# Two matrix products of a gated layer: from 64-row halves of the array to all 128 rows

## The diff under test

Every matmul takes 128 rows. The fill of a tile is five passes of 512 columns with all rows, where before a tile had ten matmuls of 64 rows, two of them of 256 columns. The second product of a tile has four sets, of one 384-column and one 192-column matmul with all rows, where before it had eight sets of 64 rows. A tile's product comes four slots after its fill (LAG), and pass n of tile m stands before set n of tile m-4, with the fifth pass behind the last set. ScalarE and VectorE work tile by tile: relu or gate of tile m, then the split of tile m-1, and the evacuation stands behind both in slot 3 of the next half. Transposes take 128 rows as well.

```diff
-DUOS = ROUND // 2
-HALF_DUOS = SLOTS // 2
-TRANSPOSE_DUO = GROUP_SLOTS.index(TA) // 2
-FIRST_DUO = 2
-SHIFT_AT, EXP_AT, SUM_AT, SCALE_AT = 2, 3, 4, 5
-ROWS = [slice(0, DB), slice(DB, P)]
+LAG = 4
+STEPS = range(LAG, LAG + ROUND)
+SHIFT_AT, EXP_AT, SUM_AT, SCALE_AT = 5, 7, 9, 11
+EVACUATE_AT = LAG - 1
...
-def parts_after(d, second_fill):
...
...
-    def duo(q, d, last=False):
-        if d == HALF_DUOS + 1:
+    def step(q, m, last=False):
+        if not skipped(m, last):
+            half, what = slot(m)
+            if is_tile(m):
+                relu(q, m)
+            else:
+                act.wait_ge(s.transposed, transposes_done(q, m))
+                (x_hi_a if what == TA else x_hi_b)(1 - half, t.work[m % BANKS])
+        if m > 0 and is_tile(m - 1) and not skipped(m - 1, last):
+            g_hi(q, m - 1)
+        if m == SLOTS + EVACUATE_AT:
             evacuate(q, 0)
-        if d == DUOS + 1:
+        if m == ROUND + EVACUATE_AT:
             evacuate(q, 1)
-        if skipped(2 * d, last):
...
+        if m == EXP_AT and not last:
             softmax_exp(q + 1)
...
-    def duo(q, d, last=False):
-        if d == HALF_DUOS + 1:
+    def step(q, m, last=False):
+        if not skipped(m, last):
+            half, what = slot(m)
+            if is_tile(m):
+                gate(q, m)
+            else:
+                dve.wait_ge(s.xt_hi_ready, inputs_split(q, m))
+                (x_lo_a if what == TA else x_lo_b)(1 - half, t.work[m % BANKS])
+        if m > 0 and is_tile(m - 1) and not skipped(m - 1, last):
+            g_lo(q, m - 1)
+        if m == SLOTS + EVACUATE_AT:
             evacuate(q, 0)
-        if d == DUOS + 1:
+        if m == ROUND + EVACUATE_AT:
             evacuate(q, 1)
-        if skipped(2 * d, last):
...
         if last:
             return
-        if d == SHIFT_AT:
+        if m == SHIFT_AT:
             softmax_shift(q + 1)
-        if d == SUM_AT:
+        if m == SUM_AT:
             softmax_sum(q + 1)
-        if d == SCALE_AT:
+        if m == SCALE_AT:
             dve.wait_ge(s.attn_ready, 4 * q + 2)
             softmax_scale(q + 1)
...
-    def transpose_columns(half, banks, columns):
-
-
-        for i in columns:
-            src = t.attn_a[:, half, i * P:(i + 1) * P] if i < GT else t.attn_b[:, half, (i - GT) * P:(i - GT + 1) * P]
-            for r in range(2):
-                rows = ROWS[r]
-                ins = nc.tensor.transpose(banks[r][:, i * DB:(i + 1) * DB], src[rows, :], t.ident[rows, rows])
+    def transpose(src, bank):
+        for i in range(src.shape[1] // P):
+            ins = nc.tensor.transpose(bank[:, i * P:(i + 1) * P], src[:, i * P:(i + 1) * P], t.ident[:])
         ins.then_inc(s.transposed, 1)
 
-    def products(m, r):
+    def products(m):
 
         half, j = slot(m)
-        bank = t.work[m % BANKS]
-        rows = ROWS[r]
         cols = slice(j * P, (j + 1) * P)
-        hi_b = bank.rearrange("p (i o c) -> p i o c", o=2, c=P)[:, :, r, :]
-        return [(bank[:], t.w_in[rows, 0, 0, cols], t.xt_a[rows, half, 0, :]),
-                (bank[:], t.w_in[rows, 0, 0, cols], t.xt_a[rows, half, 1, :]),
-                (bank[:], t.w_in[rows, 1, 0, cols], t.xt_a[rows, half, 0, :]),
-                (bank[:], t.w_in[rows, 0, 1, cols], t.xt_b[rows, half, :]),
-                (hi_b, t.w_in[rows, 1, 1, cols], block_b(t, half, r, r))]
-
-    def bank_free(q, m, last=False):
+        return [(t.w_in[:, 0, 0, cols], t.xt_a[:, half, 0, :]),
+                (t.w_in[:, 1, 0, cols], t.xt_a[:, half, 0, :]),
+                (t.w_in[:, 0, 0, cols], t.xt_a[:, half, 1, :]),
+                (t.w_in[:, 0, 1, cols], t.xt_b[:, half, :]),
+                (t.w_in[:, 1, 1, cols], t.xt_b[:, half, :])]
+
+    def bank_free(q, m, last):
 
         if skipped(m, last):
             return
-        if is_tile(m):
+        if m < 0 or is_tile(m):
             pe.wait_ge(s.g_lo_ready, tiles_done(q, m))
         else:
             pe.wait_ge(s.xt_lo_ready, inputs_split(q, m))
 
-    def fill_first(q, d, last=False):
...
+    def fill(q, m):
+        half, what = slot(m)
+        bank = t.work[m % BANKS]
+        if what == TA:
+            pe.wait_ge(s.attn_ready, 4 * q + 2 * (m // SLOTS) + 2)
+            transpose(t.attn_a[:, 1 - half, :], bank)
+        elif what == TB:
+            transpose(t.attn_b[:, 1 - half, :], bank)
+        else:
+            for i in range(5):
+                fill_pass(m, i)
+
+    def fill_pass(m, i):
+        weights, inputs = products(m)[i]
+        ins = nc.tensor.matmul(t.work[m % BANKS][:], weights, inputs, start=(i == 0), stop=(i == 4))
+        if i == 4:
+            ins.then_inc(s.filled[m % 2], 1)
+
+    def first_fill():
+
+        waits = [(s.xt_hi_ready, 1), (s.w_in_lo, 1), (s.xt_lo_ready, 1), (s.xt_lo_ready, 3), None]
+        for i, (weights, inputs) in enumerate(products(0)):
+            if waits[i] is not None:
+                pe.wait_ge(*waits[i])
+            ins = nc.tensor.matmul(t.work[0][:], weights, inputs, start=(i == 0), stop=(i == 4))
+        ins.then_inc(s.filled[0], 1)
+
+    def multiply(q, m, first, filling):
+        j = slot(m)[1]
+        pe.wait_ge(s.g_lo_ready, tiles_done(q, m))
+        for n in range(GT):
+            if filling is not None:
+                fill_pass(filling, n)
+            if j == 0 and not (first and m == 0):
+                pe.wait_ge(s.out_staged, GT * 2 * q + GT * (m // SLOTS - 1) + n + 1)
+            nc.tensor.matmul(t.sums[n][:, 0:2 * D], t.g_hi[:, m % G_SLOTS, n * P:(n + 1) * P],
+                             t.w_out[:, j, :], start=(j == 0), stop=False)
+            ins = nc.tensor.matmul(t.sums[n][:, D:2 * D], t.g_lo[:, m % G_SLOTS, n * P:(n + 1) * P],
+                                   t.w_out[:, j, 0:D], start=False, stop=(j == TILES - 1))
+            if j == TILES - 1:
                 ins.then_inc(s.sums_ready, 1)
-            elif i == len(order) - 1:
...
+        if filling is not None:
+            fill_pass(filling, GT)
+
+    def step(q, m, first=False, last=False):
+        if not skipped(m, last):
+            if not first or m >= BANKS:
+                bank_free(q, m - BANKS, last)
+            if not (is_tile(m) and is_tile(m - LAG)):
+                fill(q, m)
+        if is_tile(m - LAG):
+            multiply(q, m - LAG, first, m if is_tile(m) and not skipped(m, last) else None)
 
     pe.wait_ge(s.ident_ready, 1)
 
     for _ in range(WARM_PAIRS):
-        for r in range(2):
-            nc.tensor.matmul(t.sums[2 + r][:, 0:P], t.ident[ROWS[r], :], t.ident[ROWS[r], :], start=True, stop=True)
+        nc.tensor.matmul(t.sums[2][:, 0:P], t.ident[:], t.ident[:], start=True, stop=True)
     for k in range(K):
         pe.wait_ge(s.tap_ready, k + 1)
         transpose_tap(k)
     pe.sem_inc(s.transposed, 2)
-    first_fill(0)
...
+    first_fill()
+    for m in range(1, LAG):
+        fill(0, m)
+    for m in STEPS:
         for g in range(1, GROUPS):
-            if slot(2 * d)[1] == g * EARLY and d < HALF_DUOS:
+            if m < SLOTS and slot(m)[1] == g * EARLY:
                 pe.wait_ge(s.w_in_lo, g + 1)
-            if d == 2 * g + 1:
+        for g in range(GROUPS):
+            if m - LAG < SLOTS and slot(m - LAG)[1] == g * EARLY:
                 pe.wait_ge(s.w_out_lo, g + 1)
-        duo(0, d)
+        step(0, m, first=True)
     with nc.Fori(1, PAIRS - 1, engines=[mybir.EngineType.PE], hint_back_edge=True) as q:
-        for d in range(FIRST_DUO + 1, FIRST_DUO + 1 + DUOS):
-            duo(q, d)
-    for d in range(FIRST_DUO + 1, DUOS + 2):
-        duo(PAIRS - 1, d, last=True)
+        for m in STEPS:
+            step(q, m)
+    for m in STEPS:
+        step(PAIRS - 1, m, last=True)
```

More of the change, by code:

```diff
@@ L94, in tiles_done, with banks_filled, transposes_done @@
     return 2 * TILES * q + sum(is_tile(i) for i in range(m + 1))
[L97 to L104, removed]
+def banks_filled(q, m):
+    return 2 * TILES // 2 * q + sum(is_tile(i) and i % 2 == m % 2 for i in range(m + 1))
+def transposes_done(q, m):
+    return 2 + 4 * q + sum(not is_tile(i) for i in range(m + 1))
 def inputs_split(q, m):
-    return 3 * transposes_done(q, m // 2)
-def banks_of(t, d):
-    return t.work_all[:, 2 * d % BANKS * N:(2 * d % BANKS + 2) * N]
+    a = sum(slot(i)[1] == TA for i in range(m + 1))
+    b = sum(slot(i)[1] == TB for i in range(m + 1))
+    return 3 * (1 + 2 * q) + a + 2 * b
 def x_loads(q):
@@ L146, in pairs_of @@
     return bank[odd * DB:(odd + 1) * DB, 0:N // 2].rearrange("p (i c) -> p i c", c=P)
[L149 to L157, removed]
-def first_b(t, odd):
[L161 to L170, removed]
+def first_b(t, odd):
+    cols = t.sums[0][odd * DB:(odd + 1) * DB, :].rearrange("p (i o c) -> p i o c", o=2, c=P)
+    return cols[:, :, odd, :]
 def across_taps(ap):
@@ L306, in evacuate @@
         for n in range(GT):
-            if n % 2 == 0:
-                act.wait_ge(s.sums_ready, GT // 2 * (2 * q + half) + n // 2 + 1)
```

(129 more changed lines are left out.)

57 lines of the change are left out of this document (17 added, 40 removed).

## The computation

```python
w = weight_gen - np.max(weight_gen, axis=-1, keepdims=True)
w = np.exp(w)
w = w / (np.sum(w, axis=-1, keepdims=True) + 1e-09)
...
out = np.einsum('bshk,bskhg->bshg', w, x_unf)
...
h = x @ w_in                      # 192 -> 2048
relu6 = np.clip(h + 3.0, 0.0, 6.0)
g = h * relu6 / 6.0
return (g @ w_out).astype(np.float32)   # 2048 -> 192
```

## Where the time went without the edit

| | |
|---|---|
| median of 3 runs | 1182.51 us (1180.69 to 1183.68) |
| span of the profiled execution | 1175.9 us |
| PE busy | 1159.9 us, 99% |
| weight loads (PEld) busy | 1079.6 us, 92% |
| DVE / ACT / POOL busy | 814.3 / 662.4 / 676.1 us |
| granted TensorE clock, 30 to 1150 us | 1.00 |
| chain that ended last | PE 95%, DVE 2%, DMA 1%, ACT 1% |
| waits of PE on `g_lo`, all of them | 4.9 us |

### Profiler output for the unedited kernel

One profiled execution on the slowest core, in us unless ns is written; L12 is line 12 of the kernel. 1 busy time (PEld: TensorE's weight loads), 2 busy tenths in 40 slices (PEclk: granted clock), 3 DMA queues, 4 the chain that ended last, 5 costly groups with the idle time before them and its releaser, 6 DMA issues.

```text
span 1175.9 us, 33885 instructions
## 1 busy us (share of the span) xinstructions
PE 1159.9 (99%) x13860; PEld 1079.6 (92%) x13860; DVE 814.3 (69%) x1359; ACT 662.4 (56%) x1273; POOL 676.1 (57%) x441
## 2 busy tenths in 40 slices
PE   7999999999999999999999999999999999999998
PEld 6899999999999999999999999999999999999997
DVE  7867667676766767767677676767667677676664
ACT  4555555565555555555555555555555565556554
POOL 5791864909459193672928639095590936829200
PEclk9999999999999999999999999999999999999999
DMA  6101010010100101010010100101001010100000
GB/s 188 48 23 62 23 62 0 21 60 21 60 0 30 52 21 60 21 47 13 21 60 21 49 11 21 60 21 60 0 21 60 21 60 18 48 16 13 14 14 15
DMA packets 12230, 42.32 MB, mean 36 GB/s; under 512 B 1199, under 2 KB 5295, under 8 KB 10283
## 3 DMA queue, kind: packets, MB, share of 16 engines
q1 hardware_dynamic: 12203, 41.93, 10.1%
HBM read 29.34 MB, written 12.58 MB: 36 GB/s over the span
## 4 chain that ended last, share of the span: by engine, by line
PE 95%; DVE 2%; DMA 1%; ACT 1%; SPq 1%; issue 0%; DVEq 0%; ACTq 0%
PE sums L580 33%; PE work L544 16%; PE sums L583 15%; PE work L558 13%; PE work L559 9%; PE work L545 7%; DMA w_in_raw<-moe_w_in_dram 1%; PE work L509 1%; DVE g_lo L391 1%; DVE w_in L438 0%; ACT g_hi L296 0%; DVE work L386 0%; DVE w_out L444 0%; DVE w_exp L366 0%; ACT w_in L333 0%
## 5 line engine op out<-in xcount | busy, mean ns | idle before, releaser
L580 PE MATMUL sums<-w_out,g_hi 64*128 64x384 f32 x4096 | 630.5, 354 | 5.1 <-DVE g_lo L391 4.5
L583 PE MATMUL sums<-w_out,g_lo 64*128 64x192 f32 x4096 | 537.3, 247 | 0.0
L386 DVE SCALAR_TENSOR_TENSOR work<-relu,work 128x512 f32<-128x512 f32 x512 | 331.3, 693 | 264.1 <-ACT relu L291 263.1
L291 ACT ACTIVATE relu<-work 128x512 f32<-128x512 f32 x512 | 279.3, 601 | 342.7 <-PE work L559 339.5
L580 PEld LDWEIGHTS sums<-w_out,g_hi 64*128 64x128 f32 x4096 | 413.0, 184 | 24.7 <-issue 3.1
L583 PEld LDWEIGHTS sums<-w_out,g_lo 64*128 64x128 f32 x4096 | 418.7, 187 | 0.0
L296 ACT CAST g_hi<-work 128x512 fp32r<-128x512 f32 x512 | 301.0, 588 | 79.4 <-DVE work L386 76.8
L391 DVE TENSOR_TENSOR g_lo<-work,g_hi 128x512 fp32r<-128x512 f32 x512 | 330.4, 688 | 14.3
L198 POOL TENSOR_TENSOR pool_acc<-pool_acc,pool_prod 128x768 f32<-128x768 f32 x155 | 291.3, 1879 | 0.0
L191 POOL TENSOR_TENSOR pool_acc<-x_in,w_soft 128x768 f32<-128x768 f32 x31 | 48.8, 1576 | 416.0 <-DVE w_soft L380 404.0
L196 POOL TENSOR_TENSOR pool_prod<-x_in,w_soft 128x768 f32<-128x768 f32 x155 | 242.4, 1564 | 0.0
(11 more groups left out here) (56 smaller groups left out, 940.4 us busy)
## 6 DMA issues: line engine op xcount, KB each, us to landing
x_in<-x_dram SPq DMA_DIRECT2D x15, 1344.0 KB, 6.0
out_dram<-out_stage SPq DMA_DIRECT2D x32, 384.0 KB, 2.8
w_raw<-weight_gen_dram SPq DMA_DIRECT2D x16, 224.0 KB, 3.0
w_out_raw<-moe_w_out_dram SPq DMA_DIRECT2D x1, 1152.0 KB, 13.7
x_in<-x_dram SPq DMA_DIRECT2D x2, 384.0 KB, 5.4
w_in_raw<-moe_w_in_dram SPq DMA_DIRECT2D x1, 768.0 KB, 8.3
w_in_raw<-moe_w_in_dram SPq DMA_DIRECT2D x2, 384.0 KB, 10.3
w_out_raw<-moe_w_out_dram SPq DMA_DIRECT2D x1, 384.0 KB, 5.9
```

The costliest lines, as they stand in the source:

```text
L291: nc.scalar.activation(t.relu[:, m % 2, :], t.work[m % BANKS][:], ACT.Relu, bias=3.0).then_inc(s.relu_ready, 1)
L386: nc.vector.scalar_tensor_tensor(bank[:], t.relu[:, m % 2, :], 6.0, bank[:], ALU.min, ALU.mult).then_inc(s.gated, 1)
L580: nc.tensor.matmul(t.sums[n][:, 0:2 * D], t.g_hi[rows, m % G_SLOTS, n * P:(n + 1) * P], t.w_out[rows, j, :], start=(j == 0 and part == 0), ...
L583: ins = nc.tensor.matmul(t.sums[n][:, D:2 * D], t.g_lo[rows, m % G_SLOTS, n * P:(n + 1) * P], t.w_out[rows, j, 0:D], start=False, stop=las ...
```

## Expected

The prediction took TensorE, busy 99% of the span, to bound the kernel. It summed 1182 - 20 (pace) + 65 (wait at half changes) = 1227 us and predicted 1225 us, range 1175 to 1290.

## Measured

Slower: a run takes 13.0% more time than it did.

The changed kernel takes 1336.41 us (median of 4 runs, 1334.54 to 1336.95) for 1181.86 us of the kernel before (median of 4): a ratio of 1.130, 95% interval 1.128 to 1.132, so 154.6 us more. The forecast was 1225 us, range 1175 to 1290. The direction was right, the size was not.

A forecast was written before the change was run, and what follows sets the result against it.

The forecast's parts named there:

- The wait: At each half change, evacuation behind relu and gate of slot 3 leaves TensorE idle 2.1 us, 31 times: 65 us more.
- Both halves of the reason: At a half change, slot 3's fill ends with its step, and TensorE has one pass, 0.23 us, before needing sums back.
- granted throughout: TensorE's clock was taken as 2.4 GHz for streaming 4864 columns per tile in 2.03 us; no clock loss was priced.
- The pace: TensorE's time per tile goes from some 2.17 to 2.13 us with all rows, 20 us less over 512 tiles.
- The forecast's own upper bound: For TensorE's pace: 4864 columns at the present rows' pace need about 2.29 us per tile, 60 us more.
- The strongest way to the other side: Full-row matmuls stream at nearly 2.03 us per tile, half-change wait partly hidden: near 1160 us; chance of faster 0.15.
- The slack of a tile from fill to product: Between a tile's fill and product, two steps, over 4 us for 2 us of work, hold apart from half changes.

## Looking back

### Why the prediction was right in direction and wrong in size

**The main cause.** Of the 154.6 us, 108 come from one ordering, 71 of them as idling of TensorE and 38 as falls of its clock: in the changed kernel ScalarE and VectorE empty the sums only behind relu, gate and split of a tile whose last pass ends with the step. With the evacuation put back ahead of them, and nothing else touched, the changed kernel took 1228.0 us and not 1336.4. The other 47 us are columns, 256 more per tile: with the fifth pass cut to the columns that the kernel before has, the time was 1181.9 us, the same as before (ratio 1.001, 0.9995 to 1.002).

**The wait: right.** The forecast followed the chain relu, gate, split, first evacuation and had TensorE idle 2.1 us in each of 31 half changes, 65 us. The trace has 2.04 us, 31 times, 63.2 us. With the wait filled by throwaway matmuls, so that the clock stayed up, the late evacuation cost 1298.7 - 1228.0 = 71 us, 2.3 us each; idle time starts only at the modelled end of the last matmul, and the first one behind the wait is 0.1 us slower. Both halves of the reason were right: the same five passes in one piece, which leave more than a microsecond of work to bridge the chain, took 1225.8 us with the late evacuation still there, and in the kernel before the late evacuation alone cost 100 us, falls of the clock included.

**The clock: the term that was missing.** The sum priced the idling by its length and nothing more. At 23 of the 31 waits TensorE's granted clock went from 2.4 to 1.2 GHz, between 0.2 us before it went back to work and 1.0 us after, and this cost 1.6 us each time. With eight throwaway passes in the wait, sums just as late, the falls were gone and the kernel took 1298.7 us: the clock was worth 38 us, more than half of what the idling itself was. The forecast took the clock "granted throughout" from a kernel whose TensorE was busy for all of 1050 us between 50 and 1100 us, and carried it over to one that idles 2 us at a time.

**The pace: the step that failed most, with the wrong sign.** The forecast saw that matmuls ran slower than they stream (0.23 us for 0.213) and put part of that down to two matmuls and two loads side by side, "which goes": 2.13 us per tile, 20 us less. Nothing of it went. A tile took 2.30 us. In series that ran alone, a side-by-side pair on row halves and one matmul with all rows cost the same for every width (227.4 and 226.7 ns for 512 columns, 173.4 and 173.4 for 384), and the kernel before, given the same 512 columns in its fifth pass, took 1228.4 us, as the changed one without its wait (1228.0). What is lost over streaming belongs to the 4-byte operands. Alone they take 13 ns more than columns/2.4 GHz and no less than 112 ns, which the 192-column matmul of each set would be below; with 16-bit operands it is 2.5 ns and no floor down to 128 columns. Five passes and four sets at these prices make 2.27 us of the 2.30, for 2.03 of streaming. The forecast's own upper bound, the pace of the rows carried over to 4864 columns (60 us more), was the nearer one; the measured term is 47 us.

The sum then reads, with what was forecast in brackets: pace +47 (-20), wait +71 (+65), clock +38 (0), together 156 us for 154.6 measured. Of the 111 us between the forecast 1225 and the measured time, 67 are the pace, 38 the clock and 6 the wait. The strongest way to the other side, full-row matmuls near streaming and the wait partly hidden, did not come about in either part. The slack of a tile from fill to product held: TensorE's two waits for `g_lo`, 4.4 us together, both lie in the first 41 us, before the steady loop.

**Still open.** Why the clock fell at 23 of 31 equal waits and not at the rest; only that idling of 1.1 us never did it and 2.04 us mostly did. The length of the idling is not all: the falls at the waits that end at 642, 683 and 724 us start 0.97, 0.60 and 0.20 us after TensorE's return, the next wait has none, the one after it has its fall at 1.01 us, and so on. The moment of the wait plays a part. Also open is what the 13 ns of a 4-byte matmul are, and why they do not hold in the loop: with every 512-column pass split in two the kernel took 11 us more, where 13 ns for each added matmul make 33. With the low parts in 16 bit the kernel took 1204.7 us with passes and sets by turns and 1169.5 with the matmuls grouped by width. The trace fits this, as a 16-bit weight load isn't started early behind a 4-byte matmul, but no run takes that by itself.

### What to carry to other kernels

When TensorE's work is interleaved more finely, redo the order in which the engines behind it empty the accumulators (here `sums`). Work whose input is ready must stand ahead of work whose input comes only at the end of the step, or TensorE waits where it did not before. Price an idle stretch of TensorE twice, by its length and by the clock behind it, and check the second by filling the wait with throwaway matmuls. A loss that shows in all rows alike (here 0.23 us for a pass that streams in 0.213) is to be carried over to the new form unless a row shows that it belongs to the old one.

### What the runs showed of the hardware that was not expected

- Two 64-row matmuls side by side cost as much as one 128-row matmul of the same columns, within 1 ns and down to 128 columns (111.6 and 111.7 ns). Row halves gained only by what they leave out, here 256 columns per tile, 46 to 49 us.
- In a series alone, a 4-byte matmul costs columns/2.4 GHz plus 13 ns and at least 112 ns; with 16-bit operands it is 2.5 ns more, and 55.8 ns at 128 columns. In the kernel's loop a 4-byte pass of 512 columns behind another takes 230 ns, and splitting it in two adds 6 to 7.
- Operands of both widths by turns lose most of what 16 bit gains: 23 us gained, where the series alone would give 77. Grouped by width they gain 54 us over 4-byte operands in the same order (1169.5 for 1224.0).
- The clock may fall after TensorE is busy again (up to 1.0 us after), so the dear microseconds stand behind the wait in the trace, under other instructions than the one that waited.
